# Attention kernel on one core: the two idle matmuls of ones by ones in each head's value step are taken out

## The chip, the cores and the metric

The kernel runs on one core of one Trainium2 chip. The time is device microseconds (us) of that core for one execution of the whole program. TensorE is called PE here, its weight loads PEld, VectorE DVE, ScalarE ACT, GpSimd POOL and SyncE SP, as the profile names them. L955 is line 955 of the kernel before.

## What is computed

The program is attention followed by two mixtures of experts. Only the attention matters for this change:

```
def _attn_ref(q, k, v):                  # (4, 8, 576, 64) each
    out_d = softmax(pooled q @ pooled k.T) @ pooled v      # means over 4 rows
    out_local = softmax(masked q @ k.T) @ v                # |i - j| < 4
    return repeat(out_d, 4) + out_local
x = attn_out as (2304, 512)
x = moe(x, phi, w1, w2)                  # 8 experts, soft slots
return moe2(x, w_gate, w1, w2)           # 8 experts, dense
```

So there are 32 heads (4 batches of 8) of 576 rows by 64. Each has a local part, in which a row sees the 7 keys around it, and a pooled part of 144 rows by 144 keys.

## The kernel before

Every engine has its own list of instructions, written out by hand as loops over the same steps, and the engines meet at semaphores alone. The attention is one loop over 32 heads and four more turns that drain it: in turn h, PE makes the scores of head h, turns the probabilities of head h-4 and makes the values of head h-4. The lists of the engines in one turn are:

- PE, in this order: local scores of head h in two parts (`scores_local`, L891), the transposes of head h-4 (`turn_head`, L916 pooled and L926 local), a side job, the pooled scores (`scores_pooled`, L902), a second side job, and the values of head h-4 (`values`: pooled L943, then `keep_warm` L934, then local L955). Inside a turn the first part of the local scores comes first and the second part after the first side job.
- DVE: mask and scale of the local scores (L638), the copy of pooled transposes out of PSUM (L713), the softmax's sums and reciprocals (L721, L723, L725), the row extremes (L731, L736, L739), and, for every second head, the sum of the two parts into xT (L745, L753).
- ACT: the copies of the transposed local probabilities (L522) and the exponentials (L531 local, L538 pooled).
- POOL: the local probabilities times the reciprocal (L449), and the means over four rows of q, k and v (L411, L427, L437).

The side jobs come from a table that `plan_jobs` makes: transposes of the finished x (L972), and once per batch the dispatch of the first mixture: partial logits (L978), totals (L986), a maximum (L992, L996), the sum over slots (L1002) and over weights (L1008). DVE's share of them is L661 to L698. After turn 35 the jobs that are left (those of the last batch) run in a loop of their own, called the tail here, and each of its slots ends with `keep_warm()` too. Then come the expert stages, L1034, L1049, L1064 and L1082, and from about 270 us on the dense stage, which the change doesn't touch.

Nothing reads what `keep_warm` writes: it goes to 128 columns of PSUM bank 6 that no other instruction uses in this stage, and no semaphore is raised by it. Its lines, and how the two places call it:

```
def keep_warm():
    w.wait_ge(s_ones, 1)
    for _ in range(WARM):
        e.matmul(bank[6][:, HB * QT:HB * QT + P], ones[:, :], ones[:, :], start=True, stop=True)  # L934
...
def values(h):
...
    keep_warm()
    for j in range(HB):
...
w.wait_ge(s_x, 2 * PAIRS)
for slot in range(2 * (HEADS + V_LAG), SLOTS_USED):
    side_job(slot)
    keep_warm()
```

Each f32 matmul is issued as two weight loads and two matmuls, so one call is four PE instructions (x4 in the rows).

Of the kernel before, what the change touches and what calls it, by code (L numbers as in the profile page):

```python
# [35 lines left out]
HEADS = B * H  # L36
NLOAD, NSM, NPT = 2, 4, 2
EXP_LAG, NORM_LAG, T_LAG, V_LAG = 1, 2, 3, 4
WARM = 2
SHARED = (2, 3, 4, 7)  # L40
POOLED = 2 * KW
POOLED_OUT = HB * QT
# [125 lines left out]
def program(nc, q_d, k_d, vwin_d, vpool_d, wts_d, phi_d, gate_d, ident_d, sel_d, mask_d, out_d):  # L168
# [703 lines left out]
    def tensor(e):  # L872
# [58 lines left out]
# [4 lines that stand above are left out]
# [279 lines left out]
```

## Time and profile before

| what | us |
|---|---|
| median of 3 runs | 1193.93 |
| the three runs | 1191.11, 1193.93, 1201.08 |
| the profiled execution | 1187.75 |
| its span, first to last instruction | 1186.0 |
| PE busy in the span | 1143.5 |
| DVE busy in the span | 556.5 |

The profiled execution's time is 1.75 us more than its span. Where a stage is spoken of, its place is given in us from the span's start: the heads' loop runs to about 204, the tail to about 218, the expert stages to about 270.

### The profile page before, as it was taken

How to read it: one execution, taken by the hardware profiler on the slowest of the kernel's cores; microseconds unless marked ns; L12 is line 12 of the kernel's file. 1: busy time of each engine (PE TensorE's matmuls, PEld its weight loads, DVE VectorE, ACT ScalarE, POOL GpSimd, SP SyncE). 2: the span in 40 equal slices, each digit the busy share in tenths (PEclk: the TensorE clock that was granted, in tenths of full speed). 3: DMA queues.
4: the chain of work that ended last, by engine and by line, in shares of the span. 5: the costliest groups of instructions: out<-in, count | busy, mean ns of one | idle time of the engine just before them, and what ended most of it. 6: DMA issues, size and time to landing. Idle time of an engine off the chain costs nothing.

```text
span 1186.0 us, 14917 instructions
## 1 busy us (share of the span) xinstructions
PE 1143.5 (96%) x5905; PEld 900.0 (76%) x5905; DVE 556.5 (47%) x1049; ACT 387.8 (33%) x1027; POOL 252.0 (21%) x191
## 2 busy tenths in 40 slices
PE   5999998897999999999999999999999999999998
PEld 3776676445788888888888888888888888888887
DVE  4889896436533433353335334433433353335331
ACT  3766674124222323232214223222322232223220
POOL 5676562114011201120202111111201120302000
PEclk9999999897999999999999999999999999999999
DMA  4986631792101100110011020101100110000111
GB/s 130 269 253 225 198 98 44 314 428 83 64 1 71 55 17 1 71 72 1 10 62 71 1 72 1 71 1 71 32 41 1 71 71 1 1 1 19 45 45 54
DMA packets 16213, 92.85 MB, mean 78 GB/s; under 512 B 2352, under 2 KB 2608, under 8 KB 12048
## 3 DMA queue, kind: packets, MB, share of 16 engines
q1 hardware_dynamic: 15136, 77.21, 18.8%
q10 hardware_dynamic: 1008, 14.68, 3.4%
q8 instruction: 47, 0.77, 0.3%
q14 instruction: 22, 0.18, 0.0%
HBM read 87.17 MB, written 4.72 MB: 77 GB/s over the span
## 4 chain that ended last, share of the span: by engine, by line
PE 89%; DVE 7%; issue 2%; ACT 2%; DMA 0%; POOL 0%; SPq 0%; DVEq 0%; ACTq 0%
PE bank L1168 23%; PE bank L1170 22%; PE bank L1169 22%; PE bank L1144 6%; PE bank L891 2%; PE bank L1082 1%; PE bank L934 1%; PE bank L1130 1%; PE bank L1131 1%; PE bank L1049 1%; PE bank L902 1%; DVE stat L731 1%; PE bank L955 1%; PE bank L943 1%; DVE pl L638 1%
## 5 line engine op out<-in xcount | busy, mean ns | idle before, releaser
L1168 PE MATMUL bank<-w_hi,h_hi 128*128 128x512 f32 x1152 | 455.3, 395 | 1.4 <-DVE acc L865 1.4
L1170 PE MATMUL bank<-w_hi,h_lo 128*128 128x512 f32 x1152 | 452.0, 392 | 0.0
L1169 PE MATMUL bank<-w_lo,h_hi 128*128 128x512 f32 x1152 | 449.4, 390 | 0.0
L851 DVE SCALAR_TENSOR_TENSOR h_lo<-bank,h_hi 128x512 fp32r<-128x512 f32 (+1 forms) x320 | 203.7, 637 | 486.7 <-ACT h_hi L607 486.7
L607 ACT ACTIVATE h_hi<-bank 128x512 fp32r<-128x512 f32 (+1 forms) x320 | 177.7, 555 | 590.2 <-PE bank L1144 590.2
L1170 PEld LDWEIGHTS bank<-w_hi,h_lo 128*128 128x128 f32 x1152 | 216.3, 188 | 51.8
L1168 PEld LDWEIGHTS bank<-w_hi,h_hi 128*128 128x128 f32 x1152 | 216.6, 188 | 48.2 <-DVE acc L865 1.9
L1169 PEld LDWEIGHTS bank<-w_lo,h_hi 128*128 128x128 f32 x1152 | 216.7, 188 | 47.6
L473 POOL TENSOR_TENSOR w_lo<-ring,w_hi 128x2048 fp32r<-128x2048 f32 x15 | 69.1, 4608 | 446.3 <-ACT w_hi L577 446.3
L1144 PE MATMUL bank<-cT,tst 128*128 128x512 f32 (+1 forms) x320 | 120.1, 377 | 1.3 <-DVE h_lo L851 1.3
L483 POOL TENSOR_TENSOR w_lo<-ring,w_hi 128x512 fp32r<-128x512 f32 x36 | 54.6, 1540 | 258.4 <-ACT w_hi L615 257.9
L868 DVE SCALAR_TENSOR_TENSOR acc<-bank,prob,acc 128x512 f32<-128x512 f32 x126 | 93.5, 742 | 18.2 <-PE bank L1170 18.2
L1144 PEld LDWEIGHTS bank<-cT,tst 128*128 128x128 f32 x320 | 60.4, 189 | 14.4 <-DVE h_lo L851 1.5
L531 ACT ACTIVATE pl<-pl,stat 96x102 f32<-96x102 f32 x192 | 70.0, 373 | 0.0
L891 PE MATMUL bank<-kz,qT 128*96 128x204 f32 x192 | 51.3, 380 | 13.5 <-DMA kz<-in_k 8.6
L449 POOL TENSOR_TENSOR pl<-pl,stat 96x612 f32<-96x612 f32 x32 | 46.4, 1450 | 53.6 <-DVE stat L723 53.6
L891 PEld LDWEIGHTS bank<-kz,qT 128*96 128x96 f32 x192 | 28.7, 175 | 24.7 <-DMA kz<-in_k 8.5
L615 ACT ACTIVATE w_hi<-ring 128x512 fp32r<-128x512 f32 x64 | 40.6, 634 | 9.5 <-PE bank L1170 7.5
L538 ACT ACTIVATE pd<-bank,stat 72x144 f32<-72x144 f32 x64 | 23.5, 370 | 59.4 <-DVE stat L739 59.4
L638 DVE SCALAR_TENSOR_TENSOR pl<-bank,mask 96x204 f32<-96x204 f32 x96 | 32.0, 360 | 22.0 <-PE bank L891 12.4
L856 DVE TENSOR_TENSOR w_lo<-ring,w_hi 128x512 fp32r<-128x512 f32 x28 | 36.1, 1308 | 9.7 <-ACT w_hi L615 9.7
L531 ACT ACTIVATION_READ_ACCUMULATOR pl<-pl,stat 96x1 f32 x192 | 37.3, 195 | 0.0
(137 smaller groups left out, 845.3 us busy)
## 6 DMA issues: line engine op xcount, KB each, us to landing
ring<-in_wts SPq DMA_DIRECT2D x25, 2048.0 KB, 8.5
ring<-in_wts ACTq DMA_DIRECT2D x7, 2048.0 KB, 9.8
vwin<-in_vwin SPq DMA_DIRECT2D x16, 336.0 KB, 4.2
qT<-in_q SPq DMA_DIRECT2D x16, 288.0 KB, 3.2
kz<-in_k SPq DMA_DIRECT2D x32, 144.0 KB, 3.9
vraw<-in_vpool SPq DMA_DIRECT2D x16, 288.0 KB
out<-acc SPq DMA_DIRECT2D x18, 256.0 KB, 2.0
mask<-in_mask SPq DMA_DIRECT2D x1, 229.5 KB, 4.1
```

What stands on the lines that cost most here:

```text
L449: e.tensor_tensor(pl[:, n, :, :, :].rearrange("p t h k -> p (t h) k"), pl[:, n, :, :, :].rearrange("p t h k -> p (t h) k"), stat[:, n, 2, ...
L473: e.tensor_tensor(lo_, wt, hi_, ALU.subtract).then_inc(s_w1l, 1)
L483: e.tensor_tensor(w2_lo[:, f, :], w2_of(unit1(e_) + 1)[:, f, :], w2_hi[:, f, :], ALU.subtract).then_inc(s_w2lp, 1)
L531: e.activation(pl[:, n, j, hd, :], pl[:, n, j, hd, :], ACT.Exp, bias=stat[:, n, 0, 2 * j + hd:2 * j + hd + 1], scale=-1.0, accum_out=stat[ ...
L607: e.activation(h_hi[:, g % 2, f, 0:wd], bank[n % 3][:, 0:wd], ACT.Relu).then_inc(s_zh, 1)
L851: e.scalar_tensor_tensor(out=h_lo[:, g % 2, f, 0:wd], in0=bank[n % 3][:, 0:wd], scalar=0.0, in1=h_hi[:, g % 2, f, 0:wd], op0=ALU.max, op1= ...
L868: e.scalar_tensor_tensor(out=acc[:, T, :], in0=b[:, :], scalar=scale, in1=acc[:, T, :], op0=ALU.mult, op1=ALU.add).then_inc(s_acc, 1)
L891: mm = e.matmul(bank[part_][0:QT, 2 * KW * m:2 * KW * (m + 1)], qT[:, p, QT * t:QT * (t + 1)], kz[:, p, :, k0:k0 + KW], start=True, stop=True)
L1144: e.matmul(bank[n % 3][:, 0:P * nt], tst[:, e_ % 2, P * f:P * (f + 1)], cT[:, P * t0:P * (t0 + nt)], start=True, stop=True).then_inc(s_z, 1)
L1168: e.matmul(b[:, :], h_hi[:, g % 2, f, rows_], w2_hi[:, f, :], start=(f == 0), stop=False)
L1169: e.matmul(b[:, :], h_hi[:, g % 2, f, rows_], w2_lo[:, f, :], start=False, stop=False)
L1170: mm = e.matmul(b[:, :], h_lo[:, g % 2, f, rows_], w2_hi[:, f, :], start=False, stop=(f == FT - 1))
```

## The change

One constant is set to 0, so that `keep_warm` issues nothing at both of its places. Its wait for `s_ones` stays; that semaphore is raised once, in the first microseconds.

```diff
 EXP_LAG, NORM_LAG, T_LAG, V_LAG = 1, 2, 3, 4
-WARM = 2
+WARM = 0
 SHARED = (2, 3, 4, 7)
```

On PE, in the value step of a head (v_pool and pdT are the pooled values and probabilities, plT and vwin the local ones, L891 the next head's scores), the list is:

```order
 L902 MATMUL bank<-qk_pool 72x144 x2
 L943 MATMUL bank<-pdT,v_pool 64x144 x2
-L934 MATMUL bank<-ones 128x128 x2
 L955 MATMUL bank<-plT,vwin 64x96 x6
 L891 MATMUL bank<-kz,qT 96x204 x2
```

The local values now follow the pooled ones directly; nothing else moves. This is so in each of the 32 heads.

On PE, at the start of the tail (phi gives the partial logits, sel and part the totals), the list is:

```order
 L955 MATMUL bank<-plT,vwin 64x96 x6
-L934 MATMUL bank<-ones 128x128 x2
-L978 MATMUL bank<-xT,phi 32x288 x4
-L934 MATMUL bank<-ones 128x128 x2
-L978 MATMUL bank<-xT,phi 32x288 x4
-L934 MATMUL bank<-ones 128x128 x2
+L978 MATMUL bank<-xT,phi 32x288 x8
 L986 MATMUL bank<-sel,part 96x32 x6
```

The two groups of partial logits stand back to back, and the totals right behind them; seven more calls go further down the tail, one after each job. The lists of DVE, ACT, POOL and SP are the same before and after.

## Rows read from the trace of the kernel before

**Rows 1.** Windows of the heads' loop: stretch, length, busy time per engine, granted clock.

```profile
core 0: us, PE busy (x) PEld busy (x) DVE busy (x) ACT busy (x) POOL busy (x), PEclk, DMA share, GB/s
...
128.00:175.00 47.00, 44.94 (x393) 33.20 (x391) 43.51 (x111) 31.05 (x151) 30.55 (x33) 1.00 0.46 139
...
192.00:204.00 12.00, 11.45 (x116) 8.89 (x114) 7.55 (x20) 1.42 (x4) 2.96 (x2) 1.00 0.00 1
```

**Rows 2.** Windows of single heads, from one L955 to the next: one full, one loose.

```profile
110.73:116.03 5.30, 5.30 (x47) 4.13 (x46) 5.09 (x14) 3.70 (x18) 4.72 (x7) 1.00 0.60 185
...
42.72:47.56 4.84, 4.84 (x44) 3.85 (x43) 4.05 (x13) 3.55 (x18) 1.92 (x3) 1.00 0.93 245
```

**Rows 3.** Chain that ended last, 33 to 204 us: start, us, what (first, last L934).

```profile
37.05 0.64 PE bank L934 x4
...
202.16 0.64 PE bank L934 x4
```

**Rows 4.** Waits of DVE, 33.1 to 204 us: total us, times, longest.

```profile
DVE pl L638 <- PE bank L891: 5.5, 8, 1.1
DVE dsum L684 <- PE bank L1002: 3.4, 3, 1.5
DVE x L661 <- PE bank L972: 2.5, 3, 1.7
DVE pl L638 <- PE bank L902: 1.5, 3, 0.8
```

**Rows 5.** Lines of DVE, 33 to 204 us: busy us, mean ns | idle before.

```profile
L739 DVE TENSOR_SCALAR stat<-stat 72x2 f32<-72x2 f32 x28 | 13.5, 483 | 1.0
```

**Rows 6.** Line L739 over the whole span: duration ns min/median/max.

```profile
L739 DVE TENSOR_SCALAR stat<-stat x32: 165/220/965, 14.4 to 185.6; 72x2 f32<-72x2 f32 x32
```

**Rows 7.** Timeline of the tail: start, us, engine, line, what [idle before].

```profile
204.65 0.69 PE L978 MATMUL bank<-xT,phi 128*32 128x288 f32 x8
...
205.27 0.71 PE L934 MATMUL bank<-ones 128*128 128x128 f32 x4
...
206.67 0.41 ACT L498 ACTIVATE part<-bank 128x288 f32<-128x288 f32 x1 [0.85 <-PE bank L978]
...
207.08 1.13 PE L986 MATMUL bank<-sel,part 128*96 128x32 f32 x12
...
208.63 1.50 DVE L667 TENSOR_REDUCE dmax<-logit 96x128 f32<-96x768 f32 x1
...
213.04 1.91 PE L1002 MATMUL bank<-x,dsp 96*32 96x512 f32 x12 [0.24 <-issue]
```

**Rows 8.** Windows around falls and rises of the granted clock (columns as in rows 1).

```profile
27.00:32.40 5.40, 4.14 (x29) 2.97 (x28) 3.76 (x12) 4.64 (x26) 2.53 (x2) 1.00 0.71 191
186.60:191.20 4.60, 1.91 (x12) 0.48 (x13) 3.05 (x7) 3.70 (x19) 0.59 (x1) 1.00 0.00 0
208.00:214.00 6.00, 4.89 (x42) 3.87 (x43) 3.69 (x8) 0.66 (x2) 0.00 (x0) 1.00 1.02 434
214.90:218.00 3.10, 1.63 (x12) 1.25 (x10) 2.87 (x6) 0.00 (x0) 0.53 (x1) 1.00 0.99 423
218.00:220.00 2.00, 0.63 (x3) 0.64 (x4) 1.31 (x1) 0.00 (x0) 1.28 (x1) 0.52 0.94 401
...
224.00:226.00 2.00, 2.00 (x16) 0.30 (x8) 0.74 (x2) 0.35 (x1) 0.00 (x0) 0.77 0.00 0
```

**Rows 9.** Chain, pieces at the low and at the full clock: start, us, what.

```profile
17.05 1.18 PE bank L902 x4
...
31.26 0.64 PE bank L902 x4
...
221.66 3.57 PE bank L1049 x16
...
231.03 1.72 PE bank L1049 x16
```

## The prediction

> **What bounds the kernel now.** I read three views in this order: the windows by stretch, the windows of single heads, and then the waits of DVE beside the chain that ended last. The windows [rows 1] say that the heads' loop has two engines near their limit: from 128 to 175 us PE is busy 44.94 of 47.00 us and DVE 43.51, while ACT and POOL stand near 31. A share of 93% for DVE is almost full, since 111 instructions with a few hundredths of a us between them make up much of the rest. The single heads [rows 2] split into two kinds. In the full one (5.30 us) DVE is busy 5.09 us, so the head can hardly get shorter whatever PE does. In the loose one (4.84 us) DVE is busy 4.05 us and PE all the time; there PE sets the pace. The waits of DVE [rows 4] say how much looseness there is between 33 and 204 us: 5.5 us in 8 waits for PE's local scores L891, 1.5 us in 3 waits for L902, 3.4 us for the slot sums L1002, and 2.5 us for the transposes L972, which lie in the last heads, where DVE is busy only 7.55 of 12.00 us [rows 1]. The reader is to see that PE's busy 96% is not by itself worth a matching gain, because DVE stands right behind it.
>
> **What is removed.** One call is four PE instructions that hold PE for 0.64 us [rows 3]. There are 32 calls in the heads and 10 in the tail, 42 x 0.64 = 26.9 us of PE time. No instruction is added, none is put on another engine, and no wait is added. What matters is how much of the 26.9 us is on the path. The chain of waits from 33 to 204 us names L934 in 18 heads, the first at 37.05 and the last at 202.16 [rows 3], so 18 x 0.64 = 11.5 us is the most that the heads can give by that chain; the rest is hidden behind DVE already.
>
> *Heads up to 192 us.* Fourteen of the 18 lie here: at most 14 x 0.64 = 9.0 us. At least nothing, if DVE, which is full in heads like the full one of [rows 2], takes over at once. The row nearest to the answer is DVE's wait for L891 [rows 4]: L891 is what PE does right after L955, so it comes 0.64 us sooner, and each of the 8 waits of 5.5 / 8 = 0.69 us on average shrinks by 0.64 us or by its own length, whichever is less. Since the waits differ (the longest is 1.1) I take 0.55 us each: 8 x 0.55 = 4.4 us. I give nothing for the 3.4 us of L1002: that wait is a loop through ACT and DVE itself (exponentials, then the slot sums), with no L934 in it. I give nothing for L902 either, because its three waits lie in heads with a dispatch job, and keep that 1.5 us for the range.
>
> *Last four heads, 192 to 204 us.* The chain is PE's alone, with L934 in each: 4 x 0.64 = 2.6 us. DVE's 7.55 of 12.00 us [rows 1] would still fit into 9.4 us, so I take all of it; the least, if DVE's copies L661 come late twice, is half, 1.3 us.
>
> *Tail.* Three calls stand in front of work that others wait for: one ahead of the first group L978, one between the two groups, and one ahead of L986 [rows 7]. Without them the second group ends 2 x 0.64 = 1.3 us sooner; ACT's copy of it (0.41 us, at 206.67) follows at once, and L986 is then held by that copy rather than by L934. Before, L986 began at 207.08, which is also where that copy ended; its first half needs the first copy only, so about 0.5 us more comes back: 1.8 us, bounds 1.3 and 1.9. The other seven calls are covered: four lie under DVE's L667 (1.50 us, at 208.63) and the copies and reductions behind it, one under the way from DVE's addition through ACT's exponential to L1002, one under DVE's sum L684 behind L1002 and one under DVE's normalisation. They give nothing, and no wait that they hid becomes visible, as those waits are on DVE already.
>
> *The clock.* Its price is the other sign. At the lower level (1.2 GHz) the same group takes almost twice as long: L1049 x16 takes 3.57 us at 221.66, in the low stretch, and 1.72 us at 231.03; L902 x4 takes 1.18 us at 17.05 and 0.64 at 31.26 [rows 9] (the column reads 1.00 that early, but the durations are those of the lower level). Now the granted clock falls at about 218 us, after a stretch in which PE was busy 1.63 of 3.10 us, and is back at about 225: the windows give 0.52 from 218 to 220 and 0.77 from 224 to 226 [rows 8]. Between 208 and 214 us PE is busy 4.89 us, and five of the calls, 5 x 0.64 = 3.2 us, are part of that; without them 1.7 us of 6 is left. I expect the fall some us sooner, in time for L1002 (1.91 us [rows 7]), whose price doubles: 1.9 us. Below that end stands nothing (no earlier fall). Above it: if the return is also later, so that the low stretch lasts some 10 us instead of 7, 3.4 us more at half speed cost 1.7: 3.6 us in all. I take 1.9.
>
> *The sum.* 4.4 + 2.6 + 1.8 - 1.9 = 6.9 us. Against the profiled execution that is 1187.75 - 6.9 = 1180.9. That execution lies 6.2 us under the median of the runs shown, and none of those three was as quick, so I set the forecast against the median: 1193.93 - 6.9 = 1187.0 us, 0.6% faster. With all terms at their ends: 9.0 + 2.6 + 1.9 - 0 = 13.5 us (1180.4), and 0 + 1.3 + 1.3 - 3.6 = -1.0 us (1194.9).
>
> *One size that moves either way.* L739 is a DVE instruction of 2 elements per partition; its median is 220 ns, but in the heads it takes 483 ns on average, up to 965 [rows 5, 6]. 28 x (483 - 220) = 7.4 us of DVE's time is thus something other than its own work. As the heads' steps slide against each other, this can grow or shrink; I put a third, 2.5 us, to the range on each side and nothing in the sum. The Trainium skill, Advanced Engine Details and Errata, Mode Summary under VectorE Performance Modes, says that DVE's second port to SBUF is shared with GpSimd, so that the two block each other; by that rule the 7.4 us are waits for POOL, and a head that no longer waits for PE would still pay them, which speaks for the first rival below.
>
> **The rivals.**
>
> *DVE takes over everywhere.* The gain of the heads before 192 us is nothing, because what PE saves in loose heads is lost as waiting in the full ones behind. For it: DVE is busy 43.51 of 47.00 us from 128 to 175 us [rows 1]. Against it: 8 waits of DVE for L891. Then 0 + 2.6 + 1.8 - 1.9 = 2.5 us: 1191.4 us.
>
> *PE sets the pace wherever the chain names it.* All 18 heads pay in full and the clock costs nothing: 13.4 us, 1180.5 us. For it: the chain [rows 3]. Against it: heads without any looseness, as the full one of [rows 2], are among the 18.
>
> *The clock falls inside the heads' loop (slower).* The place is the three waits for the slot sums, where PE stands still: from 186.60 to 191.20 it is busy only 1.91 of 4.60 us [rows 8]. If the clock fell at each and two heads ran at the lower level each time, a head's PE work of 5.30 - 0.64 = 4.66 us [rows 2] would take 1.18 / 0.64 = 1.84 times that [rows 9], 8.6 us, 3.3 us more than the head takes now: 6 x 3.3 = 20 us, less the 6.9: 1207 us. It is slower by over 1% from about six heads at the lower level on. Against it: the clock was 1.00 through that very stretch, in which no L934 stands, and 1.00 from 27.00 to 32.40 us, ahead of the first L934, with PE busy 4.14 of 5.40 us [rows 8]. For it: what held in this one execution may not in each.
>
> *Transposes don't hold the clock.* Of the PE groups in a head two to four are transposes (L916, L926, L972). If only the other matmuls kept the clock up, taking out L934 could leave all 32 heads at the lower level: 32 x 3.3 = 106 us, less 6.9: about 1293 us. Against it: the same stretch from 27.00 to 32.40 us, which has transposes and no L934, stayed at 1.00. The Trainium skill, TensorE: Matmul & The Clock Gate, Part 4: PE-mode transpose, says that the full clock doesn't engage for transposes; the trace bears this out nowhere, since no stretch here is transposes alone.
>
> **How the numbers follow.** My forecast, DVE's waits for L891 shrink and the tail gives back about what the clock takes, has 55%: 1187.0 us. DVE everywhere has 25% (1191.4), PE everywhere 12% (1180.5), the clock in some heads 6% (1207), in all of them 2% (1293). A measurement of this kernel can tell about 1% from no change, which is 12 us here: the three runs alone lie 10 us apart. The range holds the forecast and the two fast rivals with the 2.5 us of sliding: 1180.5 - 2.5 = 1178.0 below, and 1194.9 + 2.5 = 1197.4, rounded to 1198, above. Under 1182.0 is faster by over 1%: the rival at 1180.5 and a little of the forecast's own spread, 13%. Slower by over 1% is the two clock rivals, 8%. The rest, 79%, is within 1%.
>
> **What would show it.** In the profile of the changed kernel the waits of DVE for L891 should be near 1 us instead of 5.5, and PE should show more idle time in full heads, whose length stays at 5.2 to 5.6 us; the last four heads should be 0.64 us shorter each; L986 should begin about 1.3 us after the first L978 instead of 207.08 - 204.65 = 2.4 us; the granted clock should read 1.00 throughout the heads from 27 us on and fall some us ahead of L1034, with L1002 near 3.8 us. Wrong would be: a granted clock of 0.50 anywhere between 33 and 200 us; full heads that get shorter by 0.64 us (PE set the pace after all); or loose heads that stay as long as they are.

## The result, and the profile after

The changed kernel takes 1190.15 us in the median of 20 runs, the kernel before 1197.27 us in 20 runs beside it. The ratio is 0.9949 with a 95% interval of 0.9928 to 0.9969 (the two medians alone give 0.9941, inside it): 0.5% faster, some 6 us, where 0.6% was forecast. One execution's time varies by some us with the clock, in both kernels; where that matters below, the low time of the clock in a run, its time at 0.50 (1.2 GHz, the lower of the two levels), is worked out as (1 - mean granted clock) x 2 x span. Time before the clock's first record in a trace is not in it (last section).

The profiled execution of the changed kernel took 1182.91 us. The page's head and its slices of the clock:

```profile
span 1181.1 us, 14582 instructions
PE 1125.9 (95%) x5737; PEld 885.9 (75%) x5737; DVE 553.6 (47%) x1049; ACT 386.4 (33%) x1027; POOL 251.4 (21%) x191
PEclk9999997797999999999999999999999999999999
```

PE lost 17.6 us of busy time (1143.5 - 1125.9), but the span lost 4.9. The windows of the changed kernel that answer to [rows 1], [rows 2] and [rows 8], with the same columns, are below. The first two stand for the stretch from 128 to 175 us and for four heads of the full kind (heads 21 to 24 of the loop), the third for a loose head, then come four stretches of the clock.

```profile
128.00:175.00 47.00, 42.41 (x382) 31.33 (x381) 43.94 (x113) 30.15 (x149) 31.42 (x33) 1.00 0.46 127
...
140.52:161.69 21.17, 19.48 (x174) 14.28 (x173) 20.45 (x56) 13.79 (x69) 15.18 (x17) 1.00 0.41 117
...
42.39:46.15 3.76, 3.76 (x40) 3.09 (x38) 3.69 (x10) 2.91 (x16) 2.85 (x4) 1.00 0.92 191
...
184.00:192.00 8.00, 6.37 (x44) 5.66 (x43) 4.80 (x12) 1.03 (x4) 1.90 (x2) 0.50 0.01 2
...
194.00:202.00 8.00, 6.87 (x80) 5.21 (x78) 4.07 (x10) 1.46 (x4) 0.00 (x0) 1.00 0.41 123
...
204.00:220.00 16.00, 10.18 (x44) 4.24 (x48) 5.26 (x11) 1.25 (x3) 1.80 (x1) 0.50 0.66 281
220.00:222.00 2.00, 2.00 (x21) 0.32 (x14) 1.81 (x6) 0.00 (x0) 0.00 (x0) 0.91 0.73 131
```

The same four heads of the kernel before:

```profile
146.70:168.28 21.58, 21.32 (x188) 16.13 (x187) 20.82 (x55) 14.59 (x72) 15.70 (x17) 1.00 0.41 116
```

There PE's busy time fell by 21.32 - 19.48 = 1.84 us, and the four heads became 0.41 us shorter: DVE was busy 20.82 us of 21.58 and is busy 20.45 of 21.17. (PE gave up more than that: with the same list PE is busy only 18.21 us in these heads once two small DVE steps are gone, in a run below, so the 19.48 hold short waits between matmuls whose times overlap.) The loose head of [rows 2] went from 4.84 to 3.76 us. A single head is a poor unit, since the next one may pay it back: with the head behind it the two went from 10.81 to 10.11 us.

What the two engines wait for in the heads' loop of the changed kernel (total us, times, longest), the answer to [rows 4], DVE and then PE:

```profile
DVE pl L638 <- PE bank L902: 4.4, 5, 1.4
DVE dsum L684 <- PE bank L1002: 4.0, 3, 2.1
DVE x L661 <- PE bank L972: 2.4, 3, 1.1
DVE pdT L713 <- PE bank L916: 1.8, 1, 1.8
DVE pl L638 <- PE bank L891: 0.4, 1, 0.4
...
PE bank L891 <- ACT pd L538: 5.8, 8, 1.4
```

DVE's wait for L891 is 0.4 us instead of 5.5, but part of it has only moved on to L902, PE's next scores: 4.4 us instead of 1.5. Together the two fell from 7.0 to 4.8 us. PE now waits in its turn: 5.8 us in 8 waits for the pooled exponentials of ACT, 0.6 us before. DVE feeds these, so PE waits for DVE through ACT.

The whole stretch from the first L955 to that of head 27 shows what DVE gained, before and then after, with L739's line after as the answer to [rows 5]:

```profile
33.10:184.97 151.87, 146.82 (x1275) 109.81 (x1274) 137.97 (x356) 101.86 (x495) 98.33 (x105) 1.00 0.65 200
...
33.41:177.62 144.21, 129.81 (x1165) 97.27 (x1163) 134.04 (x355) 99.60 (x493) 96.64 (x105) 1.00 0.68 210
...
L739 DVE TENSOR_SCALAR stat<-stat 72x2 f32<-72x2 f32 x28 | 10.8, 387 | 1.0
```

It is 7.7 us shorter. DVE's idle time in it fell by 3.7 us (13.90 to 10.17) and its busy time by 3.9, and 2.7 of the 3.9 are L739, whose mean went from 483 to 387 ns with its work unchanged.

The tail of the changed kernel, in order of time (start, us, engine, line), the answer to [rows 7]:

```profile
198.60 1.18 PE L978 MATMUL bank<-xT,phi 128*32 128x288 f32 x16 [0.76 <-DVE xT L753]
...
199.92 1.18 PE L986 MATMUL bank<-sel,part 128*96 128x32 f32 x12
...
206.04 3.63 PE L1002 MATMUL bank<-x,dsp 96*32 96x512 f32 x12 [0.89 <-issue]
...
214.14 1.91 PE L1034 MATMUL bank<-sel_n,slot_in 128*128 128x32 f32 x8 [2.35 <-DVE sel_n L765]
...
216.44 5.56 PE L1049 MATMUL bank<-ring,sinT 128*32 128x512 f32 x32 [0.38 <-DVE sinT L767]
```

L986 begins 199.92 - 198.60 = 1.3 us after the first L978, as forecast, and L1002 takes 3.63 us instead of 1.91. From the last xT (198.55) to the first L1049 it is 17.9 us; before it was 221.66 - 203.95 = 17.7. So in the two profiles the last xT came 5.4 us sooner, and nothing was gained behind it.

### The profile page after: what moved, and what is told of

It reads as the page before. It is cut to its first block, busy times and chain, and to the rows that moved or that the text cites. A ratio compares the mean times of both kernels' runs of the same rounds, so it can differ in the third digit from the quotient of the medians.

```text
span 1181.1 us, 14582 instructions
## 1 busy us (share of the span) xinstructions
PE 1125.9 (95%) x5737; PEld 885.9 (75%) x5737; DVE 553.6 (47%) x1049; ACT 386.4 (33%) x1027; POOL 251.4 (21%) x191
## 4 chain that ended last, share of the span: by engine, by line
PE 83%; DVE 11%; issue 3%; ACT 2%; DMA 0%; POOL 0%; SPq 0%; DVEq 0%; ACTq 0%
PE bank L1168 23%; PE bank L1170 22%; PE bank L1169 22%; PE bank L1144 6%; DVE stat L731 2%; DVE pl L638 2%; PE bank L1082 1%; PE bank L1130 1%; PE bank L1131 1%; PE bank L1049 1%; DVE stat L736 1%; DVE x L661 1%; PE bank L1002 1%; PE bank L891 1%; PE bank L902 1%
## 5 line engine op out<-in xcount | busy, mean ns | idle before, releaser
L891 PE MATMUL bank<-kz,qT 128*96 128x204 f32 x192 | 52.9, 390 | 18.4 <-ACT pd L538 9.5
L891 PEld LDWEIGHTS bank<-kz,qT 128*96 128x96 f32 x192 | 29.1, 178 | 31.6 <-issue 10.7
## 6 DMA issues: line engine op xcount, KB each, us to landing
ring<-in_wts ACTq DMA_DIRECT2D x7, 2048.0 KB, 10.6
```

What stands on the lines that cost most here:

```text
L891: mm = e.matmul(bank[part_][0:QT, 2 * KW * m:2 * KW * (m + 1)], qT[:, p, QT * t:QT * (t + 1)], kz[:, p, :, k0:k0 + KW], start=True, stop=True)
```

## The experiments

Every run was timed against the kernel before on the same chip; the ratios below are to it. The low time is the mean over the runs of that kernel, without the time before the first record, which in the profiled executions was 27 us before, 33 in the changed kernel and 5 with calls in PE's waits only.

| kernel | ratio, 95% interval | low time, us |
|---|---|---|
| before, 29 runs | 1 | 36 |
| changed, 20 runs | 0.9949, 0.9928 to 0.9969 | 51 |
| two pairs per call (first below) | 1.0078, 1.0050 to 1.0107 | 28 |
| calls in the heads only | 1.0014, 0.9982 to 1.0047 | 49 |
| calls in the tail only | 0.9937, 0.9903 to 0.9970 | 42 |
| no calls, copy on ACT | 0.9930, 0.9900 to 0.9961 | 54 |
| all calls, copy on ACT | 0.9989, 0.9961 to 1.0017 | 38 |
| calls in PE's waits only | 0.9866, 0.9830 to 0.9902 | 30 |
| the same, copy on ACT | 0.9851, 0.9816 to 0.9886 | 40 |
| no calls, two small DVE steps gone | 0.9861, 0.9825 to 0.9898 | 53 |
| both, calls in the waits | 0.9787, 0.9746 to 0.9828 | 36 |
| the same, copy on ACT too | 0.9760, 0.9726 to 0.9793 | 32 |

**More calls.** The constant goes the other way.

```diff
-WARM = 2
+WARM = 4
```

> Each call issues four idle matmuls of ones by ones instead of two (1.28 us of PE instead of 0.64), in the heads and in the tail. Theory (DVE stands right behind PE, so the first 0.64 us is paid only where DVE waited): now PE is past DVE in nearly every head, and the added 0.64 us is paid in nearly all of them, less what PE idles today: 32 x 0.64 - 6 = about 14 us in the heads, and 3 x 0.64 = 1.9 us in the tail: about +16 us against before, more than twice what taking the call out gave back. Rival (the calls are mostly hidden, on both sides): about +6 to +7 us, as much as the removal gained. Rival (PE alone sets the pace in every head): 32 x 0.64 + 1.9 = +22 us.

It was 0.78% slower, 6.0 to 12.8 us: the theory's 16 us lie outside, and the first rival's 6 to 7 inside. The chain of its profile shows why the theory's size was off (start, us, what; L943, L934 and L955 of one head, then L891):

```profile
107.09 0.63 PE bank L943 x4
107.73 1.09 PE bank L934 x8
108.81 0.65 PE bank L955 x12
109.46 0.86 PE bank L891 x4
```

Two more matmuls of ones cost 1.09 - 0.64 = 0.45 us of PE, not 0.64; with that size the theory's own sum is 32 x 0.45 - 6 + 3 x 0.45 = 9.8 us. Its form holds: over heads 21 to 24 this kernel takes 22.86 us with PE busy all the time and DVE 20.87 of it:

```profile
151.85:174.71 22.86, 22.86 (x204) 17.90 (x203) 20.87 (x56) 14.82 (x72) 16.18 (x18) 1.00 0.36 109
```

That is 1.28 us more than before; 4 x 0.45 = 1.8 us of PE were added, and before, PE was idle for 0.26 us of these heads. So an added pair is paid at 1.28 / 1.8 = 0.7 of its length there, the removed one, 0.79 us by the last section, at 0.41 / 3.16 = 0.13: in these heads the two directions are not alike, which the rival said they were.

**Heads or tail.** The calls are left at one of their two places.

```diff
         for slot in range(2 * (HEADS + V_LAG), SLOTS_USED):
             side_job(slot)
-            keep_warm()
```

> The calls stay in the value steps of the 32 heads and are taken out of the tail alone. Theory: the last xT stands where it stands before (near 204 us), L986 begins 1.3 us after the first L978 instead of 2.4, the granted clock falls in time for L1002, which takes about 3.6 us instead of 1.9; the tail from the last xT to the start of the first L1049 is as long as before within 1 us (before 221.66 - 203.95 = 17.7 us), and the whole is the same as before within 2 us. Rival (the tail gives back time by itself): the tail is shorter by 2 us or more and L1002 stays near 1.9 us.

```diff
             w.wait_ge(*taken(("head", h, 2)))
-            keep_warm()
```

> The calls are taken out of the value steps of the 32 heads and stay in the tail. Theory: the last xT is 5 to 8 us sooner than before (196 to 199 us), L1002 of the tail runs at the full clock (1.9 us), L986 begins 2.4 us after the first L978; the whole is 5 to 8 us faster than before and 0 to 2 us different from the changed kernel. If the low stretch of the granted clock near the last batch's sums (182.8 to 193.1 us in the changed kernel) comes from the calls missing in the heads, a stretch at 0.50 should stand between 175 and 195 us here too; if it is chance of that one execution, it need not. Rival (the gain came from the tail): the last xT within 2 us of before and the whole the same as before.

Without the calls in the tail the time is the same as before (+0.14%, interval across 1); without those in the heads it is 0.63% faster, which is all that the change brings. The expected places in time were missed, since both profiled executions had long low stretches: the last xT stood at 214.2 us in the one and at 214.4 in the other, so their stages can't be laid beside before. The tail itself can: from the last xT to the first L1049 it took 17.9 us without its calls (L986 1.3 us after L978, L1002 3.63 us) and 16.9 with them (2.4 us, 1.91 us), against 17.7 before. In the tail the calls cost about what they keep.

The granted clock is what these two profiles add. Windows of the kernel with calls in the heads only:

```profile
41.00:197.00 156.00, 149.13 (x1293) 110.63 (x1291) 140.88 (x361) 104.82 (x510) 98.93 (x104) 1.00 0.57 181
198.00:211.00 13.00, 13.00 (x74) 10.43 (x73) 4.95 (x12) 1.64 (x4) 1.48 (x1) 0.50 0.00 1
```

Windows of the kernel with calls in the tail only:

```profile
47.00:66.00 19.00, 16.24 (x153) 12.92 (x151) 18.38 (x47) 13.33 (x67) 12.72 (x15) 1.00 0.80 234
67.00:73.00 6.00, 6.00 (x36) 5.20 (x35) 3.35 (x9) 2.85 (x13) 3.92 (x5) 0.50 0.84 326
74.00:141.00 67.00, 59.73 (x539) 44.26 (x538) 61.57 (x158) 43.91 (x215) 44.33 (x48) 1.00 0.73 235
142.00:158.00 16.00, 16.00 (x79) 10.69 (x79) 10.33 (x25) 6.75 (x34) 7.51 (x8) 0.50 0.24 77
```

With the calls in the heads the clock stayed up from 41 to 197 us and fell at the sums of the last batch; without them it fell twice in the middle of the loop, at about 67 and 142 us. The fall at the last batch's sums (182.8 us in the changed kernel) is therefore not the heads' calls' doing, since it comes with them too; the falls in the middle are seen only without them. Of the four profiles with calls in the heads none has one, of the eight without them seven do. This says that such falls come, not how often: some of the profiled executions were the slowest of their kernel, as that of the calls in the tail only (1199.52 us, median 1186.66).

**Who sets the pace without the calls.** One DVE instruction of each head, the copy of the pooled transposes, goes to ACT; with no calls, and with all calls.

```diff
-                e.tensor_copy(pdT[:, t % NPT, :, :], ...).then_inc(taken(job)[0], 1)      # DVE
+                e.activation(pdT[:, t % NPT, :, :], ..., ACT.Copy).then_inc(taken(job)[0], 1)   # ACT
```

> No calls anywhere (as in the changed kernel), and the copy of the pooled transposes out of PSUM (L713, 0.44 us per head) is done by ScalarE instead of DVE. Theory (without the calls DVE sets the pace of most heads): the stretch from the first L955 to that of head 27 (144.2 us in the changed kernel) gets 5 to 8 us shorter, PE's idle time in it falls from 14.4 us to 8 or less, and the whole is 1181 to 1186 us, 0.8 to 1.2% under before. Rival (PE sets the pace of the heads in the changed kernel too): the stretch within 2 us of 144.2 and the whole near the changed kernel, 0.5% under before.

> The calls stay everywhere (as before), and the copy L713 is done by ScalarE instead of DVE. Theory (with the calls PE is at its limit in nearly all heads): the stretch from the first L955 to that of head 27 (151.9 us before) gets shorter by PE's idle time there less the waits for the sums, 2 to 3 us, clearly less than the same step gives without the calls; the whole 0.1 to 0.3% under before. Rival (DVE sets the pace before the change as well): the stretch gets shorter by as much as without the calls, 5 us or more.

With the calls the step gives -0.11%, within the noise and as expected; in its profile the first 27 heads took 148.9 us instead of 151.9. Without them it gives little: the ratio of 0.9930 lies beside the changed kernel's 0.9949, and the first 27 heads took 145.0 us in a profile with two short falls of the clock, against 144.2. That is nearer to the rival's number than to the theory's, though the interval reaches into both. Heads 21 to 24, at full clock, show where the 4 x 0.44 us went, without the calls and then with them:

```profile
141.96:162.74 20.78, 19.39 (x174) 14.28 (x173) 19.99 (x53) 14.68 (x72) 15.52 (x17) 1.00 0.42 123
...
145.35:166.56 21.21, 21.21 (x187) 16.08 (x186) 19.77 (x52) 15.55 (x76) 16.06 (x18) 1.00 0.39 118
```

With the calls PE is busy all of the 21.21 us, and the step took 0.37 us off these heads. Without them it took no more, 0.39 us, where the theory had clearly more, and PE has not become the limit: it is busy 19.39 of 20.78 us, and DVE still 19.99. Of the 1.76 us that the four copies took, DVE's busy time gave back 0.46. Its own small instructions wait, as the timeline of the kernel without calls shows (L720 and L738 are L721 and L739 of the kernel before; start, us, engine, line):

```profile
154.19 0.22 DVE L738 TENSOR_SCALAR stat<-stat 72x2 f32<-72x2 f32 x1
...
155.95 0.67 POOL L427 TENSOR_TENSOR qk_pool<-half_sum 128x288 f32<-128x288 f32 x1
155.97 0.66 DVE L720 TENSOR_SCALAR stat<-stat 96x8 f32<-96x8 f32 x1
...
158.85 0.83 DVE L738 TENSOR_SCALAR stat<-stat 72x2 f32<-72x2 f32 x1
161.68 0.16 DVE L720 TENSOR_SCALAR stat<-stat 96x8 f32<-96x8 f32 x1
```

The same instruction takes 0.16 or 0.66 us, 0.22 or 0.83. At 155.95 POOL begins a sum of 0.67 us, and L720 of 155.97 ends as it does. This is no single case: of L720 and L738 in this trace, all 36 that take over 0.2 us end 0.02 to 0.03 us after an instruction of POOL does, and the 28 others take 0.15 to 0.19 us. The same holds for all 31 long ones of L721 and L739 in the kernel before. So the theory needed a correction: it is DVE together with its stalls behind POOL that sets the pace. The next run tests that.

**The stalls taken away.** The scaling L739 is done by ACT, and the addition of 1e-9 to the sums (L721) is left out, in a kernel without calls.

```diff
-                e.tensor_scalar(stat[:, n, 1, :], stat[:, n, 1, :], EPS, None, ALU.add).then_inc(s_rec, 1)
...
-                e.tensor_scalar(pooled_stat[:, n, 0, :], pooled_stat[:, n, 0, :], -SCALE / POOL ** 2, None,
-                                ALU.mult).then_inc(s_dmaxes, 1)
...
+                e.activation(pooled_stat[:, n, 0, :], pooled_stat[:, n, 0, :], ACT.Copy,
+                             scale=-SCALE / POOL ** 2).then_inc(s_dneg, 1)
```

> No calls anywhere (as in the changed kernel). Two small DVE instructions per head that are stretched while POOL works are taken off DVE: L739 (scaling of the pooled maximum, 2 elements per partition) is done by ScalarE, and L721 (adding 1e-9 to the softmax sums) is left out, so the output lacks that addition. Theory (without the calls the full heads are paced by DVE together with its stalls behind POOL): the stretch from the first L955 to that of head 27, 144.2 us in the changed kernel, gets 6 to 10 us shorter, more than the 2 to 3 us that clean heads gained when the longer copy L713 (0.44 us) went, and the whole is 1.0 to 1.4% under before. Rival (only DVE's own work counts, 0.22 + 0.16 us per head): 1 to 2 us shorter, the whole 0.5 to 0.7% under before. Rival (the hop through ScalarE adds latency to the pooled exponentials, and ScalarE sets the pace): no shorter or longer.

The ratio is 0.9861, within the theory's range and outside both rivals'. By the whole alone the first rival is not out, as 32 heads at 0.33 us of unstalled work would be 10.6 us, 0.9%. Heads 21 to 24 part the two; the second line is the last kernel below, in which DVE's copy is gone too:

```profile
144.26:162.96 18.70, 18.21 (x173) 14.24 (x171) 17.91 (x48) 14.61 (x73) 15.60 (x17) 1.00 0.42 128
...
134.31:152.99 18.68, 18.19 (x173) 14.22 (x173) 16.98 (x45) 15.64 (x76) 15.92 (x17) 1.00 0.43 127
```

18.70 us against 21.17 in the changed kernel: 2.47 us or 0.62 us per head, where the two instructions alone, unstalled, are 0.165 + 0.16 = 0.33 (0.165 is L739's shortest [rows 6]; its median of 0.22 already holds a short stall). DVE's busy time in them fell by as much, 20.45 - 17.91 = 2.54 us, so the stalls did not move to other instructions. PE is busy 18.21 of 18.70 us, and taking 0.93 us more off DVE leaves the heads at 18.68: now PE is at its limit again, and of the 4 x 0.79 us that L934 took in these heads, 21.58 - 18.70 = 2.88 are really gained. (The stretch of the first 27 heads can't be compared: in this profile the clock came up only at about 53 us.)

**Calls only where PE waits.** The low time costs something, so the idle matmuls go where PE stands still anyway, and none into the value steps.

```diff
+        fill(10)                                   # before the first scores
...
+                if 1 <= h <= 3:
+                    fill(4)                        # ahead of the second part of the scores
...
+                fill(2, into=b)                    # each batch: ahead of the slot sums
+                fill(5 if b0 == B - 1 else 2, into=b)   # and of the weight sums
...
+        fill(8)                                    # tail: ahead of L1034
```

and in the same way 4 ahead of the maximum and of its spread in the last batch, and 2, 3, 4, 4 and 7 at the waits between the last expert and the dense stage.

> No calls in the value steps; idle matmuls of ones by ones only where PE waits for others: 10 before the first scores, 4 in each of the turns 1 to 3, 2 ahead of each wait for the slot sums and the weight sums, 4 to 8 ahead of each wait of the tail, and 2 to 7 ahead of the waits between the last expert and the dense stage. They go to PSUM banks that nobody reads then. Theory (the low stretches of the clock cost PE time, which is why the change gave back less than the heads gained): low time per run from about 51 us in the changed kernel to 25 or less, L1002 of the tail in 1.9 us, L1034 in about 1.0, the first L1049 x16 in about 1.8, the whole 1178 to 1183 us, 1.1 to 1.6% under before. Rival (low stretches fall on time in which PE waits anyway): the whole within 2 us of the changed kernel, 0.4 to 0.7% under before.

> Both together: idle matmuls in PE's waits alone, and the copy L713 on ScalarE. Theory: the two gains add, since one takes DVE time out of the heads and the other low-clock time out of the start, the tail and what follows: 1172 to 1178 us, 1.5 to 2% under before. Rival (they share the same time): no better than the better of the two by more than 2 us.

1179.35 us, 0.9866: the gain of the change is more than doubled by putting the calls elsewhere. Low time fell from 51 to 30 us, a little short of the 25 expected, as the clock still fell in the heads' loop (four short falls and one of 10 us in the profiled execution, the slowest of the six). That understates it, since the full clock also came sooner, at 5 us instead of 33. In the tail and behind it the expected durations came:

```profile
212.92 1.91 PE L1006 MATMUL bank<-x,dsp 96*32 96x512 f32 x12 [0.20 <-ACT dsp L512]
219.27 1.08 PE L1042 MATMUL bank<-sel_n,slot_in 128*128 128x32 f32 x8 [0.59 <-DVE sel_n L765]
220.74 3.88 PE L1057 MATMUL bank<-ring,sinT 128*32 128x512 f32 x32 [0.38 <-DVE sinT L767]
```

These are L1002, L1034 and two groups of L1049: 1.91, 1.08 and 3.88 us, against 3.63, 1.91 and 5.56 in the changed kernel, 4.2 us in the two profiles, where the whole gained some 10. How much each place gives was not tried. With the copy on ACT as well it is 0.9851, not told apart from 0.9866: the theory that these two add fell, as it had to once the copy alone was seen to give little.

**Together.** The small steps off DVE, with the calls in PE's waits, and then the copy on ACT too. L721's addition is left out in both.

> The two small DVE instructions as in the run before, and idle matmuls in PE's waits alone (start, batch sums, tail, ahead of the dense stage). L721's addition of 1e-9 is left out here too. Theory: the two gains add: 1.8 to 2.6% under before (1164 to 1174 us). Rival (the same time): within 0.3% of filling the waits alone (1.3% under before).

> As the run before, and the copy L713 on ScalarE as well; L721's addition of 1e-9 is left out. Theory: with the stalls gone, DVE's own 0.44 us per head is worth its length in full heads until PE sets the pace: 2 to 5 us less than the run before. Rival (ScalarE, now with both, or PE is the limit): the same within 2 us, or slower.

0.9787 and 0.9760: the gains add for the most part (0.9861 x 0.9866 = 0.973 would be the whole of both). The copy on ACT took 1.7 us more off the median (1168.6 to 1166.9), within the intervals of the two: the rival's size, as in the full heads (18.70 and 18.68 us above). The last is the best of all: 1166.9 us, 2.4% under before and about 1.9% under the changed kernel. Its addition of 1e-9 to sums that are at least 1 is below what f32 keeps.

## Why the prediction was right, and where its sizes were off

- **The outcome**: 0.6% was forecast, 0.51% measured; the median of 1190.15 lies in the range. The sum came out near for two errors of opposite sign, so part of the agreement is luck.
- **What is removed, 0.64 us per call**: off. The chain said 0.64 us, but what PE gets back is more. Before, L943 began at 109.45 and L891 at 111.37, 1.92 us later; in the changed kernel, where the matmuls of L943 and L955 are interleaved (below), it is 152.03 - 150.90 = 1.13 us, and so it is in every head at the full clock. A call is worth 0.79 us of PE, 32 of them 25 us instead of 20.5.
- **Heads up to 192 us, 4.4 us**: the mechanism was right in part, the size too small. DVE's waits for L891 went from 5.5 to 0.4 us, and the full heads kept their length (0.41 us over four). In the two profiles, the first 27 heads went from 151.9 to 144.2 us, 7.7 us. But these are not 8 waits that were worth more than 0.55 us each: as those for L902 grew, DVE's waits for PE's scores fell by only 7.0 - 4.8 = 2.2 us over the loop, less than "8 x 0.55 = 4.4 us". The other term that was mis-sized is L739's stretch, to which the prediction gave "nothing in the sum" and 2.5 us of the range: it shrank by 13.5 - 10.8 = 2.7 us. Of the 2.8 us that are left, most is where the stretch of 27 heads cuts DVE's list at its two ends. Why L739 shrank was not tried; it ends when an instruction of POOL does, and the steps slid against each other.
- **Last four heads, 2.6 us**: the step failed, since a low stretch of the clock lay on them, where the forecast had none: its clock term lay in the tail alone. From the L955 of head 27 to the last xT it took 18.98 us before (184.97 to 203.95) and takes 20.9 (177.65 to 198.55). What the step alone is worth stays open. The one profile without these calls whose clock stayed up there, that of the last kernel, has 15.6 us from that L955 to the one of head 31, against 17.8 before, but other steps were changed in it too.
- **Tail, 1.8 us**: right. L986 began 1.3 us after L978, as forecast, and 1.37 us after the last xT (198.55) instead of 207.08 - 203.95 = 3.13.
- **The clock, 1.9 us**: right in the tail, wrong ahead of it. L1002 at the lower level took 3.63 us, near the forecast's 3.8, and from L986 to the first L1049 it took 16.52 us instead of 14.58: 1.94 us. (The low stretch was 17 us long, though, where 10 was the upper end.) That the clock would read 1.00 in the heads from 27 us on was wrong: it was 0.50 from about 183 to 193 us, which the prediction had named as a sign of being wrong, and in other kernels without the calls it fell in the middle of the loop. Low time per run rose from 36 to 51 us. Over the 29 runs of before, an execution is 0.38 us longer for each us of low time, over the 20 of the changed kernel 0.45; by these slopes 15 us more low time gives back some 6 us, not 1.9. This is an estimate from how executions of one kernel differ; no run shows it by itself.
- **The sum, once more**: in the two profiles the last xT came 5.4 us sooner, where the heads' terms gave 7.0, and the tail with its clock took 0.2 us back, where 1.8 - 1.9 = -0.1 was forecast. By the slopes, the change would give about 12 us at equal low time (6 measured and 6 given back), where the prediction had 8.8; and it takes 6 back, where the prediction had 1.9.
- **DVE takes over everywhere**: right for the full heads, wrong for the loose ones. The piece that I had only put into the range, L739's stretch, is what decides in the full heads: with L739 and L721 off DVE they are 0.62 us shorter each. (The prediction's 7.4 us took the median of 220 ns for L739's own time; against its shortest, 165 ns, the stretch is 28 x 318 = 8.9 us.) The Trainium skill, Advanced Engine Details and Errata, Mode Summary under VectorE Performance Modes, has GpSimd and DVE's two-port instructions block each other, since DVE's second port is shared with GpSimd; the trace agrees as far as DVE's side goes, in that L720 at 155.97 takes 0.66 us beside a sum of POOL that began at 155.95 and lasted 0.67, and 0.16 us at 161.68.
- **The clock falls inside the heads' loop**: it does, in seven of eight profiles without the calls, so the place that I gave to it as evidence (27 to 32 us, 186.6 to 191.2 us at 1.00) was too little: one execution that stayed up doesn't tell about the next. It did not make the kernel slower, because the falls are short: about 7 and 17 us in the kernel with calls in the tail only, and 34 us in the first 27 heads of the profile that has the most of it, where the rival needed six heads at the lower level, some 50 us.
- **Transposes don't hold the clock**: not as a whole, since the heads ran at full clock for most of the time with L934 gone. Whether transposes count for less was not tried.

## What to carry to other kernels

Idle matmuls that keep the clock up are free only where PE waits: in a step that PE paces they cost their full length. Here they were worth more in PE's waits (1.34% under before) than left out altogether (0.51%). Taking work off an engine that is 96% busy gives back what the next engine allows; read that engine's own waits (here 5.5 us), where they move to, and its stretched small instructions before counting the instructions removed. And look at more than one execution's clock before saying that it holds.

## What the runs showed of the hardware that was not expected

A full-width matmul between two groups costs more than its own time. The rows of PE around one value step (start, us, line; L943 of one half, L955 in both halves), in the kernel before and then in the changed one:

```profile
109.45 0.70 PE L943 MATMUL bank<-pdT,v_pool 72*64 72x144 f32 x4
110.08 0.71 PE L934 MATMUL bank<-ones 128*128 128x128 f32 x4
110.73 0.72 PE L955 MATMUL bank<-plT,vwin 102*64 102x96 f32 x12
111.37 0.41 PE L891 MATMUL bank<-kz,qT 128*96 128x204 f32 x1
...
150.90 0.58 PE L943 MATMUL bank<-pdT,v_pool 72*64 72x144 f32 x3
151.20 0.30 PE L955 MATMUL bank<-plT,vwin 102*64 102x96 f32 x1
151.32 0.29 PE L943 MATMUL bank<-pdT,v_pool 72*64 72x144 f32 x1
151.33 0.77 PE L955 MATMUL bank<-plT,vwin 102*64 102x96 f32 x11
152.03 0.41 PE L891 MATMUL bank<-kz,qT 128*96 128x204 f32 x1
```

The first L955 starts before the last L943: both use 64 of the 128 output rows, and the two groups run into each other. The halves matter: here, where L943 writes the half that the first L955 writes too, that L955 starts 0.30 us after L943, and in every second head, where L943 writes the other half, it starts 0.01 us after. With L934, which uses all 128, between them they stood apart, 0.64 + 0.64 + 0.65 = 1.93 us; without it they take 1.13. So the first pair of idle matmuls cost 0.79 us, and the second pair, in the run with two, 0.45.

The granted clock reads 1.00 in every profile from the start to its first record, yet there the durations are those of the lower level wherever scores were made before that record: L902 x4 took 1.18 us at 17.05 and 0.64 at 31.26 [rows 9]. So the low times above leave this stretch out. When the full clock comes differs from one execution to the next: at about 27 us before, 41 in the kernel with calls in the heads only, 46 in the one with calls in the tail only.
